# Keys and queries in one 128-column state product, with evictions across the halves, in a chunked delta-rule attention

**Trace summary.** How to read it: one execution, slowest core, us unless ns; L and a number is a source line. 1 busy time by engine, 2 the same in 40 slices (tenths; PEclk the granted TensorE clock), 3 DMA queues, 4 the chain that set the end, 5 groups by cost and what they waited for, 6 DMA issues and landing times. The chain is left out here.

```text
span 791.3 us, 23202 instructions
## 1 busy us (share of the span) xinstructions
PE 631.3 (80%) x10218; PEld 557.1 (70%) x10219; DVE 210.6 (27%) x427; ACT 186.7 (24%) x486; POOL 192.1 (24%) x497
## 2 busy tenths in 40 slices
PE   3548788878888888692037999999999999989863
PEld 3347776767777777541037999999999999985422
DVE  4224344445543332224012100001111000007103
ACT  5434344344443111136111000010000000104102
POOL 3355445555445430103700000000000000002730
PEclk9999778688877655695559999999999999999977
DMA  6776667677655430481475040404224040413976
GB/s 142 131 125 116 102 99 130 117 128 128 114 94 94 80 61 3 153 328 50 159 244 189 0 160 0 159 3 156 83 76 159 0 159 0 159 38 137 401 263 239
DMA packets 225268, 98.47 MB, mean 124 GB/s; under 512 B 194464, under 2 KB 217376, under 8 KB 225184
## 3 DMA queue, kind: packets, MB, share of 16 engines
q1 hardware_dynamic: 197920, 87.36, 41.2%
q10 hardware_dynamic: 24960, 4.72, 3.4%
q0 software_dynamic: 2304, 5.13, 1.8%
HBM read 77.65 MB, written 19.54 MB: 123 GB/s over the span
## 5 line engine op out<-in xcount | busy, mean ns | idle before, releaser
L836 PE MATMUL ebank<-xsT,wb 128*128 x768 | 144.9, 348 | 4.0 <-issue 4.0
L836 PEld LDWEIGHTS ebank<-xsT,wb 128*128 128x128 f32 x768 | 141.5, 191 | 5.4 <-issue 5.2
L844 PE MATMUL ebank<-hT,wb 128*128 128x216 f32 x768 | 142.8, 346 | 0.0
L844 PEld LDWEIGHTS ebank<-hT,wb 128*128 128x128 f32 x768 | 140.3, 190 | 0.0
L882 DVE TENSOR_SCALAR hT<-ebank 128x432 f32<-128x432 f32 x48 | 29.2, 607 | 249.2 <-PE ebank L836 249.2
L1189 POOL MEMSET own<- 128x8 f32 x1 | 0.1, 106 | 311.7 <-POOLq L759 311.7
L859 ACT COPY yT<-ebank 128x432 f32 x16 | 8.3, 520 | 233.5 <-PE ebank L844 233.5
L424 POOL TENSOR_TENSOR inv<-inv,tmp 128x15 f32<-128x15 f32 (+4 forms) x180 | 50.7, 282 | 14.1
L423 POOL TENSOR_TENSOR tmp<-blk,inv 128x15 f32<-128x15 f32 (+4 forms) x180 | 48.3, 268 | 13.3
L272 ACT ACTIVATE MB<-mask,bet 128x64 f32<-128x64 f32 x192 | 48.3, 336 | 0.0
L823 PE MATMUL ebank<-ident,x_rows 128*128 128x128 f32 x72 | 11.1, 329 | 45.4 <-DMA x_rows<-sorted_rows 45.4
(11 more groups left out here) (210 smaller groups left out, 768.0 us busy)
## 6 DMA issues: line engine op xcount, KB each, us to landing
wb<-in_moe_w SPq DMA_DIRECT2D x26, 1536.0 KB, 10.2
lt_rows<-LP SPq DMA_DIRECT2D x48, 128.0 KB, 3.9
TK<-inverse_rows SPq DMA_DIRECT2D x12, 512.0 KB, 4.8
x_rows<-in_moe_w SPq DMA_DIRECT2D x4, 1536.0 KB, 12.6
x_rows<-sorted_rows SPq DMA_DIRECT2D x4, 1155.0 KB, 10.3
k_sb<-in_k SPq DMA_DIRECT2D x48, 96.0 KB, 3.3
q_sb<-in_q SPq DMA_DIRECT2D x48, 96.0 KB, 3.4
v_sb<-in_v ACTq DMA_DIRECT2D x24, 192.0 KB, 4.6
```

The source lines that it names most:

```text
L836: mm = pe.matmul(bank[b][:, at:at + WIN], wb1[:, half, i, f * P:(f + 1) * P], xsT[:, i, bass.ds(col, WIN)], start=(i == 0), stop=(i == KT ...
L844: mm = pe.matmul(bank[HB + d // PER][:, d % PER * WIN:(d % PER + 1) * WIN], wb2[:, half, f, d * P:(d + 1) * P], hT[:, f, :], start=(f == 0 ...
```

**Timings so far.**

| | before |
|---|---|
| median of 3 runs | 797.05 us (787.74 to 797.2) |
| the profiled execution, time | 793.03 us |
| its span | 791.3 us |
| mean granted TensorE clock | 0.863 |
| TensorE busy, share of the span | 80% |
| VectorE, ScalarE, GpSimd busy | 27%, 24%, 24% |

**Reference program.**

```python
def _attn_ref(q, k, v, beta):              # (4, 8, 768, 48) float32
    k_n = k / (np.linalg.norm(k, axis=-1, keepdims=True) + 1e-06)
    state = np.zeros((B, H, D, D))
    for t in range(S):
        y[:, :, t] = einsum('bhd,bhde->bhe', q[:, :, t], state)
        v_old = einsum('bhde,bhd->bhe', state, k_n[:, :, t])
        state = state + beta[:, :, t] * einsum('bhd,bhe->bhde', k_n[:, :, t], v[:, :, t] - v_old)
```

**Patch.** KQ is laid out anew, so that the keys and the queries of one sequence are 128 neighbouring columns. One product per head and sequence multiplies both with the state: z comes out on the lower 64 partitions and y on the upper 64, and the two sequences lie in different columns. VectorE reads z from the lower half in two operations, of which one writes the upper half of its result, and ScalarE copies y from the upper half in two operations likewise. The outputs, which add to y, are formed in two rounds of one sequence's columns each, the first ahead of the state update's products and the second behind them.

```diff
--- before.py
+++ after.py
@@ -79,7 +79,7 @@
         k_sb = sb("k_sb", [P, K_RING, 2, H, DP])
         q_sb = sb("q_sb", [P, 2, 2, H, DP])
         v_sb = sb("v_sb", [P, V_RING, 2, H, D])
-        KQ = sb("KQ", [P, RING, 2, NPAIR, P])
+        KQ = sb("KQ", [P, RING, NPAIR, 2, 2, C])
         LP = sb("LP", [P, RING, 2, H, C])
         MB = sb("MB", [P, 2, H, 2, C])
         TK = sb("TK", [P, 2, 2, H, 2, C2])
@@ -110,7 +110,7 @@
         kn_rdy, mb_rdy = sem("kn_rdy"), sem("mb_rdy")
         pe_tr, pe_sc, pe_e, pe_t = sem("pe_tr"), sem("pe_sc"), sem("pe_e"), sem("pe_t")
         pe_yi, pe_u1, pe_r2, pe_u2 = sem("pe_yi"), sem("pe_u1"), sem("pe_r2"), sem("pe_u2")
-        pe_s, pe_y = sem("pe_s"), sem("pe_y")
+        pe_s, pe_y0, pe_y = sem("pe_s"), sem("pe_y0"), sem("pe_y")
         ev_l = sem("ev_l")
         ev_tr, ev_sc, ev_e, ev_w = sem("ev_tr"), sem("ev_sc"), sem("ev_e"), sem("ev_w")
         ev_z, ev_u1, ev_z2, ev_ub, ev_s, ev_y = sem("ev_z"), sem("ev_u1"), sem("ev_z2"), sem("ev_ub"), sem("ev_s"), sem("ev_y")
@@ -161,14 +161,6 @@
                         mm = pe.transpose(TS[:, w, p * P:(p + 1) * P], rows[:, 2 * p:2 * p + 2].rearrange("p h d -> p (h d)"), ident[:, :])
                     mm.then_inc(pe_tr, 1)
 
-            def state_products(c, w, at, first):
-                for p in range(NPAIR):
-                    for g in range(2):
-                        for f in range(2):
-                            mm = pe.matmul(ZS[half(f), g, at + p * D:at + (p + 1) * D], KQ[half(g), c % RING, w, p, half(f ^ g)],
-                                           ST[half(g), c % 2, f, p], start=first or p == 0, stop=first, skip_group_check=True)
-                return mm
-
             turn(0)
             pe.wait_ge(bet_rdy, 1)
             for n in range(SLOTS):
@@ -176,15 +168,19 @@
                 if c is not None:
                     at_least(pe, ev_s, c - 1)
                     at_least(pe, ev_y, c)
-                    state_products(c, 0, 0, True)
-                    state_products(c, 1, ZC, False).then_inc(pe_yi, 1)
+                    for f in range(2):
+                        for p in range(NPAIR):
+                            for g in range(2):
+                                mm = pe.matmul(ZS[:, g, f * ZC + p * D:f * ZC + (p + 1) * D], KQ[half(g), c % RING, p, f ^ g].rearrange("p w t -> p (w t)"),
+                                               ST[half(g), c % 2, f, p], start=(f == 0 and p == 0), stop=False, skip_group_check=True)
+                    mm.then_inc(pe_yi, 1)
                 if a is not None:
                     pe.wait_ge(ev_tr, 2 * a + 2)
                     for p in range(NPAIR):
                         for g in range(2):
                             for r in range(2):
                                 mm = pe.matmul(TS[half(r), g, p * P:(p + 1) * P].rearrange("p (w t) -> p w t", w=2),
-                                               KQ[half(g), a % RING, 0, p, half(r)], KQ[half(g), a % RING, :, p, half(r)], start=True, stop=True)
+                                               KQ[half(g), a % RING, p, r, 0], KQ[half(g), a % RING, p, r], start=True, stop=True)
                     mm.then_inc(pe_sc, 1)
                 if c is not None:
                     pe.wait_ge(ev_z, c + 1)
@@ -237,18 +233,21 @@
                 if c is not None:
                     pe.wait_ge(ev_ub, c + 1)
                     pe.wait_ge(pe_yi, c + 1)
-                    for p in range(NPAIR):
-                        for g in range(2):
-                            for f in range(2):
-                                mm = pe.matmul(ZS[half(f), g, ZC + p * D:ZC + (p + 1) * D], LP[half(f ^ g), c % RING, 1, g * NPAIR + p],
+                    def outputs(f):
+                        for p in range(NPAIR):
+                            for g in range(2):
+                                mm = pe.matmul(ZS[half(1), g, f * ZC + p * D:f * ZC + (p + 1) * D], LP[half(f ^ g), c % RING, 1, g * NPAIR + p],
                                                UB[half(f ^ g), g * NPAIR + p], start=False, stop=True, skip_group_check=True)
-                    mm.then_inc(pe_y, 1)
+                        return mm
+                    outputs(0).then_inc(pe_y0, 1)
                     for p in range(NPAIR):
                         for g in range(2):
                             for f in range(2):
                                 mm = pe.matmul(UY[half(g), f, ZC + p * D:ZC + (p + 1) * D], k_sb[half(f ^ g), c // 2 % K_RING, c % 2, 2 * p + g],
                                                UB[half(f ^ g), g * NPAIR + p], start=True, stop=True)
                     mm.then_inc(pe_s, 1)
+                    pe.wait_ge(pe_y0, c + 1)
+                    outputs(1).then_inc(pe_y, 1)
 
         @block.scalar
         def _(act):
@@ -264,7 +263,7 @@
             def turned(s):
                 for w in range(2):
                     act.wait_ge(pe_tr, 2 * s + w + 1)
-                    act.copy(KQ[:, s % RING, w].rearrange("p q n -> p (q n)"), TS[:, w]).then_inc(ev_tr, 1)
+                    act.copy(KQ[:, s % RING, :, :, w].rearrange("p q r t -> p (q r) t"), TS[:, w].rearrange("p (x t) -> p x t", t=C)).then_inc(ev_tr, 1)
 
             def mask_beta(s):
                 at_least(act, ev_sc, s - 1)
@@ -309,8 +308,10 @@
                     turned(a + 1)
                 if c is not None:
                     act.wait_ge(pe_y, c + 1)
-                    act.copy(x_rows[:, c, 0:DM].rearrange("p (q g d) -> p g q d", q=NPAIR, g=2),
-                             ZS[:, :, ZC:2 * ZC].rearrange("p g (q d) -> p g q d", q=NPAIR)).then_inc(ev_y, 1)
+                    for f in range(2):
+                        ins = act.copy(x_rows[half(f), c, 0:DM].rearrange("p (q g d) -> p g q d", q=NPAIR, g=2),
+                                       pairs(ZS[half(1), :, f * ZC:(f + 1) * ZC]))
+                    ins.then_inc(ev_y, 1)
 
         @block.vector
         def _(dve):
@@ -349,9 +350,11 @@
                 if c is not None:
                     dve.wait_ge(pe_yi, c + 1)
                     dve.wait_ge(v_in[c // 2 % V_RING], 32 * (c // (2 * V_RING) + 1))
-                    dve.tensor_tensor(heads(ZB[:, 0]),
-                                      v_sb[:, c // 2 % V_RING, c % 2].rearrange("p (q g) d -> p g q d", g=2),
-                                      pairs(ZS[:, :, 0:ZC]), ALU.subtract).then_inc(ev_z, 1)
+                    for f in range(2):
+                        ins = dve.tensor_tensor(heads(ZB[half(f), 0]),
+                                                v_sb[half(f), c // 2 % V_RING, c % 2].rearrange("p (q g) d -> p g q d", g=2),
+                                                pairs(ZS[half(0), :, f * ZC:(f + 1) * ZC]), ALU.subtract)
+                    ins.then_inc(ev_z, 1)
                 if n % 2 == 0 and n // 2 + 1 < CHUNKS:
                     sums(n // 2 + 1)
                 if a is not None:
```

**Estimate beforehand.** The prediction took TensorE's fixed order of product batches in the attention to set the pace: 0.5 + 1.1 + 0.3 + 0 - 0.3 = 1.6 us a set, 24 sets 38 us, on 797 giving 835 us, range 806 to 860.

**Effect.** Change in run time: +14.0%.

| | before | after |
|---|---|---|
| median | 796.38 us (4 runs) | 906.84 us (904.38 to 910.92, 4 runs) |
| ratio, 95% interval | | 1.1401 (1.1348 to 1.1455) |
| span of the profiled execution | 791.3 us | 903.4 us |
| its mean granted TensorE clock | 0.863 | 0.801 |
| from the first set's state products to the last set's | 253.5 us | 360.6 us |

The change costs 110 us. The last line of the table is read from the starts of the state products (63.27 to 316.78 us before, 63.19 to 423.79 us after): 107 of the 112 us by which the span grows lie there, so nearly all of it is 23 sets that take 15.7 us each in place of 11.0.

The account below looks back on a forecast made before the run.

Parts of the forecast that it names:

- state products "no change, between -0.5 and +0.9" a set: State products: half the instructions, but two array halves with twice the columns replace four quarters; no change from 1.09 us.
- the pace of the quarters: Outputs' basis: for the same 32 instructions, line 206 on two quarters takes 1.12 us, line 224 on four 0.67.
- Outputs, +0.5 us a set: Outputs: each round writes only the upper half, so two quarters of the array work instead of four; +0.5 us a set.
- y eviction, +1.1 us: Output copies after the update: the next state products wait for both, with about 0.1 us hand-over; +1.1 us a set.
- z eviction in two operations, +0.3 us: VectorE's z reads: two operations of 0.56 us replace one, partly hidden by score products; +0.3 us a set.
- Credit for stalls of TensorE that nothing but instruction issue explains, -0.3 us: TensorE issue stalls: fewer instructions, and the new wait covering such stalls, return 0.3 us a set.

**Why the prediction was wrong.**

The change was forecast to be slower, 835 us, and measured 906.84: the direction held, the size was off by a factor of three.

- **Main cause.** More than half of the loss comes from the state products in their 128-column form, by their own time and by the lower clock that came with them. With only these products cut back to 64 columns, and every other part of the change kept, the kernel took 841.5 us in place of 906.8: 65 of the 110 us.
- **The step that failed: state products "no change, between -0.5 and +0.9" a set.** A set's batch of them went from 1.96 to 3.65 us at the low clock (1.2 GHz) and from 1.15 to 1.99 at the high one (2.4 GHz): +0.84 is just inside the stated bounds, +1.7 is nearly twice their upper end, and neither is near the zero that went into the sum. Half the instructions did not help, since a matmul instruction occupied its part of the array about twice as long for twice the columns: 1.96 us x 4 quarters / 64 instructions is 0.12 us for 64 columns, 3.65 us x 2 halves / 32 instructions is 0.23 us for 128. The single records of the two traces agree: in the batch of 1.96 us four matmuls start close together every 107 ns, in that of 3.65 us two every 213 ns. Twice the time for each, half as many side by side, half as many in all: the batch nearly doubles. The prediction weighed both factors and still put the middle at zero; the pace of the quarters, which it had used for the outputs, gave the answer. The Trainium skill, in "TensorE: Matmul & The Clock Gate", section "LDWEIGHTS (loading the stationary operand)", says that loading weights takes time by their columns and not by their rows. The traces go the same way: at the low clock in both, the mean weight load of the batch was 220 ns for 64x64 before and 327 ns for 64x128 after.
- **What it left out: the clock.** The sum was made from durations at the high clock, and kept the clock as it was. The changed kernel's sets were granted 0.50 to 0.65 from 130 us on; on the mean from 130 to 260 us it was 0.57, and 0.80 before. Two batches that the change doesn't touch show the price: the score products grew from 33.7 to 46.6 us in all, and the first batch that completes the inverse from 31.9 to 46.1 us, 1.1 us a set for these two alone (the groups of the two kernels in order, before and after):

```profile
L186 PE MATMUL apair<-KQ 64*64 64x128 f32 x768 | 33.7, 317 | 5.4 <-ACT KQ L267 4.1 <-issue 1.3
L206 PE MATMUL apair<-TK,LP 64*64 64x32 f32 x768 | 31.9, 236 | 8.5 <-DMA TK<-inverse_rows 4.8 <-issue 3.7
...
L182 PE MATMUL apair<-KQ 64*64 64x128 f32 x768 | 46.6, 417 | 4.1 <-ACT KQ L266 4.1
...
L202 PE MATMUL apair<-TK,LP 64*64 64x32 f32 x768 | 46.1, 292 | 2.6 <-DMA TK<-inverse_rows 2.6
```

  The lower clock came with the 128-column products: with them it was 0.54 (130 to 260 us) when most of the wait for y was taken away, and without them 0.71 with the wait in place and 0.79 with both undone. Why this form lowers it is open. A longer batch alone does not: the kernel before, with its 64-column products ordered so that 32 instructions in a row use the same two quarters, had 56.9 us of state products in place of 37.5 and took 800.0 us against 796.1, at a clock of 0.84.
- **Outputs, +0.5 us a set.** The outputs use two quarters of TensorE's array in place of four, and that mechanism held. At the low clock, outputs and update went from 1.80 to 2.85 us, +1.05; the size was read at the high clock.
- **y eviction, +1.1 us.** The copies of y now lie between two sets. Right: TensorE waited 1.16 us a set, and with the clock equal 1.11 us lay between the start of the copies and the next state products. In the kernel before, the same move with one copy cost 18 us in all (814.2 us). Taking the second round back ahead of the update in the changed kernel returned only 12.6 us (894.3 us), as the two rounds then wait for each other.
- **z eviction in two operations, +0.3 us.** In the last sets, where no new set enters, 0.54 us, the second operation, since no score products are there to hide it. In the others TensorE never waited for it, so the term was too large there: the matmuls' waits for it grew from 4.0 to 7.2 us in all.
- **Credit for stalls of TensorE that nothing but instruction issue explains, -0.3 us.** Too small: these stalls of the matmuls, 17.8 us in all from 63 to 264 us before, are not in the waits after at all. It was lost in the rest.

At the low clock in both kernels the four terms, 1.68 + 0.54 + 1.05 + 1.11 us, add up to 4.38 of the 4.39 us by which one of the last sets grew. In the main part, where new sets still enter, the larger credit and the lower clock pull against each other, and a set grew by 4.6 us on the mean over 17 sets. With the products cut back and both rounds of outputs ahead of the state update the kernel took 826.1 us, by the ratio 2.7% or 21 us over before; these were not taken apart by a run, and are by the trace the two rounds of outputs with their waits, and the evictions in two operations. That the direction was right is no luck, since the waits and the outputs did cost what was argued; but the two largest losses, the 128-column products and the clock, were not in the sum.

**What to carry to other kernels.**

Count the work on a divided array by the time that each part of it is occupied, not by instructions: here a product with twice the columns on twice as much of the array halved the instructions and nearly doubled the batch (1.96 to 3.65 us). Whether it pays where instructions are what limits a batch, no run here shows. Before summing durations, ask at which granted clock each row was taken, and price the sum at the low level too; compare untouched batches before and after to see what the clock alone has done. An accumulator that moves to one half of the partitions can also take away the parallelism of what adds to it (+1.05 us a set here) and double the operations that empty it (+0.54 and +1.11 us).

**What the runs showed of the hardware that had not been expected.**

- A longer TensorE batch can come with a higher clock: 56.9 us of state products in place of 37.5 went with 0.84 in place of 0.79 from 100 to 260 us, and with 0.66 in place of 0.50 in the last sets, so that the solve's first batch took 0.54 us instead of 0.86. The runs don't show what decides it.
- Matmuls that use different parts of the array don't start strictly in program order. In the changed kernel's timeline of TensorE's matmuls, 100 to 150 us, products of the state update start between outputs that precede them in the program:

```profile
109.70 0.77 PE L239 MATMUL apair<-UB,LP 64*64 64x48 f32 x10
110.17 0.34 PE L246 MATMUL apair<-UB,k_sb 64*64 64x48 f32 x2
110.27 0.31 PE L239 MATMUL apair<-UB,LP 64*64 64x48 f32 x2
```

  The Trainium skill, in "TensorE: Matmul & The Clock Gate", section "The mechanism", says that matmuls start and end strictly in program order. The starts in this trace differ from that, and the measurement decides; ends are modelled in these records.
- The record of the granted clock can begin late. The changed kernel's sets from 63 to 129 us are given a clock of 1.00, and the state products in the first four of them take 3.65 us, which is the pace of the low clock. The durations of known batches tell the level better there. The mean of 0.801 for the whole execution is too high by it: 64 us at 1.00 in place of 0.50 make an estimated 0.035 of the mean, and the other three executions of the kernel have 0.768 to 0.776.
